# Low halves of the second weight ahead of the denominators on GpSimd, row maxima ahead of the quotient on VectorE, routing constants spread over five blocks

## The chip, the core and the metric

One NeuronCore of a Trainium2 chip runs the whole program. The metric is the device time of one launch in microseconds (us); less is better. The engines are called by the names of the profile: PE (TensorE, matmuls), PEld (its weight loads), DVE (VectorE), ACT (ScalarE), POOL (GpSimd) and SP (SyncE, which issues most DMAs).

## What is computed

Three stages follow each other: windowed attention over 2 x 8 heads of 768 positions, a dense layer pair with a rational activation, and a mixture of eight experts with one expert for each token.

```python
# attention: B, H, S, D = 2, 8, 768, 64; 4 sink keys and a window of 128
scores = np.where(keep, scale * q @ k.T, -1e9)
a = np.exp(scores - max); a = a / (sum(a) + 1e-9)
x = (a @ v) as [1536 tokens, 512]
# dense pair, w_in [512, 2048], w_out [2048, 512]
h = x @ w_in
P = a[0] + a[1] * h + a[2] * h * h + a[3] * h * h * h
Q = 1.0 + abs(b[0]) * abs(h) + abs(b[1]) * h * h
x2 = (P / (Q + 1e-6)) @ w_out
# routing over E = 8 experts, capacity 384, F = 1024
logits = x2 @ w_gate;  expert = argmax(logits);  gate = softmax(logits)[expert]
out = gate * (relu(x2 @ w1[expert]) @ w2[expert])
```

## The kernel before

**Tiling.** The 1536 tokens are four groups of 384 (`GT`); a group passes through 16 blocks of 128 hidden columns (`FB`), so there are 64 blocks, numbered `i`. In block `i` PE runs `hidden(i)`, the first matrix product into the PSUM bank `sc_odd[i % 2]`, and `down(i - 2)`, which adds the block before the last one into the three `y` banks. Each product is made of three, with a high and a low half of both operands (`three`), so that w_lo, x_lo and g_lo are needed beside w_hi, x_hi and g_hi.

**The activation of a block** goes round three engines. ACT `magnitude(i)` writes |h| to `h_inv` (L1277). POOL `denominator(i)` makes the quadratic in two instructions (L704, L707). ACT `reciprocal(i)` does Ln and Exp (L1266, L1269) and waits for DVE's numerator ahead of the Exp. ACT `numerator(i)` (L1284) and DVE `numerator(i)` (L1544, L1546) make the cubic. DVE `refine(i)` (L1527, L1530) and `quotient(i)` (L1536) end it and signal `g_ready`. ACT `g_high(i)` (L1294) rounds it, and POOL `g_low(i)` (L712) makes the rest. `down(i)` waits for g_low, and `hidden(i + 2)` waits for `g_ready`, since refine uses the bank of h as its scratch.

**Attention inside the loop.** The first 16 of the 56 units of attention run ahead of the loop. The others run in pairs of steps ("rows") at the blocks listed in `ROWS`: in such a block PE turns the normalised probabilities of the pair (`turn`), multiplies by v (`values`), and computes the scores of the next pair (`score_pair`). In the block behind it DVE takes the maxima (`row_max`, L1466, four instructions), ACT the exponentials (`exponent`, L1208, four), and DVE normalises (`pair_inverse`, `normalize_pair`, L1491, L1493, L1502). ACT copies the turned pair out of PSUM (`pair_out`, L1236), and x_high and x_low take the outcome. A block behind a row block is one for which `after_row(i)` holds. The rows stand at 1, 3, 6, 8, 11, 13, then every second block from 15 to 29, then 31, 34, 37, 40, 43 and 46.

**Weights.** 32 chunks of weights (16 of w_in, 16 of w_out) are loaded by SP into stage slots, rounded to w_hi by POOL, ACT (even chunks of w_out) or DVE (odd ones), and POOL makes w_lo (`weight_low`, L695). `down(i)` needs the low half of chunk 16 + i.

**Routing of a finished group** runs in pieces beside the blocks of the next one: `TAIL_OF` says in which block PE and DVE do which piece in the PSUM banks `sc_even`, which the scores use too, so PE waits there until the maxima of the last scores are taken; `NEXT_OF` says in which block DVE does which of its own pieces. The constants for it are made by POOL in block 16 (`route_consts`).

**What sets the order.** Every engine runs its instructions in the order in which its block of code writes them, and waits on semaphores; the loops over `i` of the five engines are written by hand.

## Time and profile before

| | |
|---|---|
| median of 3 runs | 464.37 us (463.1 to 467.37) |
| the profiled execution itself | 460.35 us, of which the span of instructions is 458.6 us |
| PE busy | 417.9 us, 91% |
| DVE busy | 330.6 us, 72% |
| ACT busy | 276.9 us, 60% |
| POOL busy | 273.7 us, 60% |
| granted TensorE clock, mean | 0.983 |
| largest shares of the chain that ended last | PE 39%, DVE 24%, ACT 16%, POOL 13% |

The span runs from the first to the last instruction. Busy time of an engine is the time in which one of its instructions runs. Idle time is shown with what released the engine. The chain that ended last is followed back from the last instruction, at each step to what released it.

### The profile page before, as it was taken

The numbers are of one execution on the slowest core, as the hardware profiler recorded it, in microseconds if no ns is written. First come the engines' busy times: TensorE is split into PE (matmuls) and PEld (weight loads), VectorE is DVE, ScalarE is ACT, GpSimd is POOL, SyncE is SP. The second block draws the span as 40 slices with busy tenths as digits, with TensorE's granted clock in tenths as the row PEclk, the third lists the DMA queues.
The fourth block names the chain that finished last, engine by engine and source line by source line (L and its number), as shares of the span: only waits on it lengthen the run. The fifth ranks groups of instructions, "written<-read, shape, count | busy, mean of one in ns | idle before, by whom it ended". The sixth has DMA issues, their size and how long they took to land.

```text
span 458.6 us, 8268 instructions
## 1 busy us (share of the span) xinstructions
PE 417.9 (91%) x2690; PEld 348.9 (76%) x2691; DVE 330.6 (72%) x918; ACT 276.9 (60%) x700; POOL 273.7 (60%) x297
## 2 busy tenths in 40 slices
PE   8998699799998699999788999999979999999994
PEld 5667587677877587878667787888768888879973
DVE  3876676777775778778777877787977598973355
ACT  6997566656665666764665766666457667673300
POOL 7994569668777355444544554554458966668301
PEclk9999889899999899999999999999999999999999
DMA  7993233941321312211021122000053300004001
GB/s 219 357 288 95 70 102 83 324 109 58 93 82 36 111 55 58 57 55 50 6 58 55 27 98 56 13 1 1 0 184 115 94 24 24 0 1 138 1 24 48
DMA packets 30075, 37.49 MB, mean 82 GB/s; under 512 B 3536, under 2 KB 21968, under 8 KB 30032
## 3 DMA queue, kind: packets, MB, share of 16 engines
q1 hardware_dynamic: 29552, 35.39, 25.3%
q0 software_dynamic: 480, 1.57, 1.0%
q8 instruction: 22, 0.36, 0.3%
q14 instruction: 21, 0.17, 0.1%
HBM read 29.87 MB, written 7.08 MB: 81 GB/s over the span
## 4 chain that ended last, share of the span: by engine, by line
PE 39%; DVE 24%; ACT 16%; POOL 13%; issue 7%; POOLq 0%; DVEq 0%; ACTq 0%
PE y L829 15%; PE sc_odd L829 13%; PE sc_even L829 7%; ACT prob L1208 7%; POOL h_den L704 6%; POOL h_den L707 5%; DVE h_den L1527 4%; DVE h_num L1536 4%; DVE sc_odd L1530 4%; ACT h_inv L1266 3%; ACT sc_odd L1269 2%; DVE h_num L1546 2%; ACT h_inv L1277 2%; DVE h_num L1544 2%; POOL w_lo L695 1%
## 5 line engine op out<-in xcount | busy, mean ns | idle before, releaser
L704 POOL TENSOR_SCALAR h_den<-h_inv,coef 128x384 f32<-128x384 f32 x64 | 57.1, 892 | 84.9 <-ACT h_inv L1277 84.6
L712 POOL TENSOR_TENSOR g_lo<-h_num,g_hi 128x384 fp32r<-128x384 f32 x64 | 65.0, 1016 | 60.7 <-ACT g_hi L1294 60.7
L829 PE MATMUL sc_odd<-x_hi,w_hi 128*128 128x384 f32 x256 | 89.0, 348 | 3.9 <-DVE h_num L1536 3.2
L829 PE MATMUL y<-w_hi,g_hi 128*128 128x512 f32 x192 | 81.0, 422 | 10.7 <-POOL w_lo L695 9.7
L829 PE MATMUL sc_odd<-x_hi,w_lo 128*128 128x384 f32 x256 | 86.4, 337 | 0.0
L829 PE MATMUL sc_odd<-x_lo,w_hi 128*128 128x384 f32 x256 | 85.9, 336 | 0.0
L1527 DVE SCALAR_TENSOR_TENSOR h_den<-h_den,coef,sc_odd 128x384 f32<-128x384 f32 x64 | 39.2, 612 | 53.2 <-ACT sc_odd L1269 53.0
L829 PE MATMUL y<-w_hi,g_lo 128*128 128x512 f32 x192 | 77.1, 402 | 0.0
L829 PE MATMUL y<-w_lo,g_hi 128*128 128x512 f32 x192 | 76.9, 400 | 0.0
L1266 ACT ACTIVATE h_inv<-h_den,coef 128x384 f32<-128x384 f32 x64 | 39.4, 615 | 52.9 <-POOL h_den L707 52.0
L707 POOL TENSOR_TENSOR h_den<-h_den,h_inv 128x384 f32<-128x384 f32 x64 | 68.1, 1064 | 5.3
L1294 ACT CAST g_hi<-h_num 128x384 fp32r<-128x384 f32 x64 | 33.0, 515 | 62.7 <-DVE h_num L1536 62.6
L829 PEld LDWEIGHTS sc_odd<-x_hi,w_hi 128*128 128x128 f32 x256 | 48.0, 188 | 11.1 <-DVE h_num L1536 4.3
L1208 ACT ACTIVATE prob<-prob,neg_max 112x244 f32<-112x244 f32 (+1 forms) x112 | 52.9, 476 | 3.8 <-DVE neg_max L1466 3.7
L829 PEld LDWEIGHTS y<-w_hi,g_hi 128*128 128x128 f32 x192 | 37.3, 194 | 18.9 <-issue 11.8
L829 PEld LDWEIGHTS sc_odd<-x_lo,w_hi 128*128 128x128 f32 x256 | 48.1, 188 | 1.4
L829 PEld LDWEIGHTS sc_odd<-x_hi,w_lo 128*128 128x128 f32 x256 | 48.0, 188 | 0.0
L829 PEld LDWEIGHTS y<-w_hi,g_lo 128*128 128x128 f32 x192 | 37.0, 193 | 8.5
L1284 ACT ACTIVATE h_num<-sc_odd,coef 128x384 f32<-128x384 f32 x64 | 42.7, 668 | 0.0
L829 PEld LDWEIGHTS y<-w_lo,g_hi 128*128 128x128 f32 x192 | 37.3, 194 | 6.0
L1546 DVE SCALAR_TENSOR_TENSOR h_num<-h_num,coef,sc_odd 128x384 f32<-128x384 f32 x64 | 39.3, 614 | 2.3
L1536 DVE SCALAR_TENSOR_TENSOR h_num<-h_num,coef,sc_odd 128x384 f32<-128x384 f32 x64 | 39.3, 614 | 2.3
(247 smaller groups left out, 777.0 us busy)
## 6 DMA issues: line engine op xcount, KB each, us to landing
qk<-ah SPq DMA_DIRECT2D x40, 178.0 KB, 2.9
stage<-wh SPq DMA_DIRECT2D x26, 256.0 KB, 3.3
vs<-ah SPq DMA_DIRECT2D x48, 128.0 KB, 2.8
sw<-w SPq DMA_DIRECT2D x16, 256.0 KB, 2.9
result<-zeros SPq DMA_DIRECT2D x1, 3072.0 KB, 13.3
x_dram<-x2s SPq DMA_DIRECT2D x12, 256.0 KB, 2.4
spare<-wh SPq DMA_DIRECT2D x6, 256.0 KB, 4.3
qk_spare<-ah SPq DMA_DIRECT2D x8, 178.0 KB, 4.3
```

Of the source, the lines that this page charges most:

```text
L704: nc.gpsimd.tensor_scalar(h_den[:, s], u, coef[:, AB + 1:AB + 2], coef[:, AB:AB + 1], ALU.mult, ALU.add).then_inc(lin_ready, 1)
L707: nc.gpsimd.tensor_tensor(h_den[:, s], h_den[:, s], u, ALU.mult).then_inc(den_ready, 1)
L712: nc.gpsimd.tensor_tensor(g_lo[:, s], h_num[:, s], g_hi[:, s], ALU.subtract).then_inc(glo_ready, 1)
L829: return nc.tensor.matmul(dst, lhsT, rhs, start=start, stop=stop)
L1208: last = nc.scalar.activation(prob[0:QT, s % PROBS, h, 0:n], prob[0:QT, s % PROBS, h, 0:n], ACT.Exp, bias=neg_max[0:QT, s % PROBS, h:h + 1 ...
L1266: nc.scalar.activation(h_inv[:, s], h_den[:, s], ACT.Ln, bias=coef[:, C_ONE:C_ONE + 1]).then_inc(ln_ready, 1)
L1284: nc.scalar.activation(h_num[:, s], hidden_bank(i)[:, 0:GT], ACT.Identity, bias=coef[:, NA + 2:NA + 3], scale=coef[:, NA + 3:NA + 4]).then ...
L1294: nc.scalar.copy(g_hi[:, s], h_num[:, s]).then_inc(ghi_ready, 1)
L1527: v.scalar_tensor_tensor(h_den[:, s], h_den[:, s], coef[:, C_ONE:C_ONE + 1], r, ALU.add, ALU.mult).then_inc(err_ready, 1)
L1530: v.scalar_tensor_tensor(r, h_den[:, s], 2.0, r, ALU.subtract, ALU.mult).then_inc(rec_ready, 1)
L1536: v.scalar_tensor_tensor(h_num[:, s], h_num[:, s], coef[:, NA:NA + 1], hidden_bank(i)[:, 0:GT], ALU.add, ALU.mult).then_inc(g_ready, 1)
L1546: v.scalar_tensor_tensor(h_num[:, s], h_num[:, s], coef[:, NA + 1:NA + 2], h, ALU.add, ALU.mult).then_inc(num2_ready, 1)
```

## The change

The code of PE and SP is the same; the tables that steer them are edited, and the order of work on POOL, ACT and DVE is changed.

- POOL: `weight_low(16 + i - 1)` stands at the start of block `i` instead of behind its denominator; the low halves of chunks 16 and 17 and the high half of chunk 17 (which DVE made in block 2) are made ahead of the loop. `g_low(i - 1)` stands ahead of `denominator(i)` in the blocks behind a row as before, but no longer in block 2 (`quick`). `route_consts` is cut into five parts for blocks 17 to 21.
- DVE: `row_max` stands ahead of `refine` and `quotient` in all blocks behind a row (before, in block 2 alone). `normalize_pair` moves to the block ahead of the row that uses it; where rows are two blocks apart that is the same block.
- ACT: in a block behind a row the exponentials come first, then x_high, then g_high (before: g_high, x_high, exponentials). `pair_out` comes ahead of ACT's numerator.
- Tables: the last rows stand at 31, 34, 37, 39, 42 and 45; some pieces of routing move by one block; the first gathers of the experts come one block later.

```diff
-ROWS = [1, 3, 6, 8, 11, 13, *range(FB - 1, 2 * FB - 1, 2), *range(2 * FB - 1, 3 * FB, 3)]
+ROWS = [1, 3, 6, 8, 11, 13, *range(FB - 1, 2 * FB - 1, 2), 31, 34, 37, 39, 42, 45]
...
-NEXT_OF = {25: (0, [4]), 27: (0, [5, 7]), 29: (0, [8]), 30: (0, [9]), 31: (0, [10]),
-           41: (1, [4]), 42: (1, [5]), 44: (1, [7]), 45: (1, [8]), 46: (1, [12]), 47: (1, [9, 10])}
+NEXT_OF = {24: (0, [4]), 26: (0, [5, 7]), 28: (0, [8]), 30: (0, [9]), 32: (0, [10]),
+           41: (1, [4]), 43: (1, [5]), 44: (1, [7, 8]), 46: (1, [12]), 47: (1, [9, 10])}
...
+CONSTS_AT = [FB + 1 + k for k in range(5)]
...
+def quick(i):
+    return i > 2 and after_row(i)
...
         for s in range(SPLIT_FIRST):
             weight_high(s)
             weight_low(s)
+        weight_low(FB)
+        weight_high(FB + 1)
+        weight_low(FB + 1)
         pool.wait_ge(coef_ready, 3)

         for i in range(NI):
-            if i >= 2 and after_row(i):
+            if 3 <= i <= FB:
+                weight_low(FB + i - 1)
+            if quick(i):
                 g_low(i - 1)
             denominator(i)
-            if i == 1:
-                weight_low(FB)
-            if i >= 1 and not (i >= 2 and after_row(i)):
+            if i >= 1 and not quick(i):
                 g_low(i - 1)
-            if 2 <= i <= FB:
-                weight_low(FB + i - 1)
...
-            if i == FB:
-                route_consts()
+            if i in CONSTS_AT:
+                route_consts(CONSTS_AT.index(i))
...
-            if after_row(i):
-                g_high(i - 1)
-                x_high(TURN_OF[i - 1])
             if i - 1 in SCORE_OF:
                 for s in steps_of(SCORE_OF[i - 1]):
                     exponent(s)
+            if after_row(i):
+                x_high(TURN_OF[i - 1])
+            if quick(i):
+                g_high(i - 1)
             if i != 1:
                 magnitude(i)
...
+            elif i in TURN_OF:
+                pair_out(TURN_OF[i])
             numerator(i)
...
-            if i == 2:
-                for s in steps_of(SCORE_OF[1]):
+            if i - 1 in SCORE_OF:
+                for s in steps_of(SCORE_OF[i - 1]):
                     row_max(s)
             if i >= 1:
                 refine(i - 1)
                 quotient(i - 1)
-            if i - 1 in SCORE_OF and i > 2:
-                for s in steps_of(SCORE_OF[i - 1]):
-                    row_max(s)
             if after_row(i):
                 x_low(TURN_OF[i - 1])
+            if i > 1 and i + 1 in TURN_OF:
+                pair_inverse(TURN_OF[i + 1])
+                normalize_pair(TURN_OF[i + 1])
             if i in TAIL_OF:
                 tail_out(*TAIL_OF[i])
-            if i - 1 in SCORE_OF:
-                pair_inverse(SCORE_OF[i - 1])
-                normalize_pair(SCORE_OF[i - 1])
```

How the rows of three engines stand, before and after (the line numbers of the changed kernel are 11 to 17 higher).

POOL, at the start of the loop, kernel before: the last chunk ahead of the loop, the denominators of blocks 0 and 1, and block 2.

```order
L684 CAST w_hi<-spare 128x512
L695 TENSOR_TENSOR w_lo<-spare,w_hi 128x512
L704 TENSOR_SCALAR h_den<-h_inv,coef 128x384
L707 TENSOR_TENSOR h_den<-h_den,h_inv 128x384
L704 TENSOR_SCALAR h_den<-h_inv,coef 128x384
L707 TENSOR_TENSOR h_den<-h_den,h_inv 128x384
L695 TENSOR_TENSOR w_lo<-stage,w_hi 128x512
L712 TENSOR_TENSOR g_lo<-h_num,g_hi 128x384 x2
L704 TENSOR_SCALAR h_den<-h_inv,coef 128x384
L707 TENSOR_TENSOR h_den<-h_den,h_inv 128x384
L695 TENSOR_TENSOR w_lo<-stage,w_hi 128x512
L704 TENSOR_SCALAR h_den<-h_inv,coef 128x384
```

The same place, changed kernel.

```order
L695 CAST w_hi<-spare 128x512
L710 TENSOR_TENSOR w_lo<-spare,w_hi 128x512
L710 TENSOR_TENSOR w_lo<-stage,w_hi 128x512
L695 CAST w_hi<-stage 128x512
L710 TENSOR_TENSOR w_lo<-stage,w_hi 128x512
L719 TENSOR_SCALAR h_den<-h_inv,coef 128x384
L722 TENSOR_TENSOR h_den<-h_den,h_inv 128x384
L719 TENSOR_SCALAR h_den<-h_inv,coef 128x384
L722 TENSOR_TENSOR h_den<-h_den,h_inv 128x384
L727 TENSOR_TENSOR g_lo<-h_num,g_hi 128x384
L719 TENSOR_SCALAR h_den<-h_inv,coef 128x384
L722 TENSOR_TENSOR h_den<-h_den,h_inv 128x384
```

The two low halves and one high half of w_out stand ahead of the first denominator, and g_low(1), the second of the pair before, stands behind the denominator of block 2.

DVE, block 9, behind the row of block 8, kernel before: the refinement and quotient of block 8, the maxima of the next pair (one of four shown, the others are like it), then the normalisation and the numerator.

```order
L1527 SCALAR_TENSOR_TENSOR h_den<-h_den,coef,sc_odd 128x384
L1530 SCALAR_TENSOR_TENSOR sc_odd<-h_den,sc_odd 128x384
L1536 SCALAR_TENSOR_TENSOR h_num<-h_num,coef,sc_odd 128x384
L1466 ISA prob,neg_max<-sc_even,masks 112x244
L1466 ISA neg_max 112x1
...
L1516 TENSOR_TENSOR x_lo<-turned,x_hi 128x2x112
L1491 TENSOR_SCALAR row_eps<-row_sum 112x4
L1493 RECIPROCAL row_inv<-row_eps 112x4
L1502 TENSOR_TENSOR prob<-prob,row_inv 112x4x244
L1544 TENSOR_TENSOR h_num<-h_num,sc_odd 128x384
L1546 SCALAR_TENSOR_TENSOR h_num<-h_num,coef,sc_odd 128x384
```

The same place, changed kernel.

```order
L1483 ISA prob,neg_max<-sc_even,masks 112x244
L1483 ISA neg_max 112x1
...
L1544 SCALAR_TENSOR_TENSOR h_den<-h_den,coef,sc_odd 128x384
L1547 SCALAR_TENSOR_TENSOR sc_odd<-h_den,sc_odd 128x384
L1553 SCALAR_TENSOR_TENSOR h_num<-h_num,coef,sc_odd 128x384
L1533 TENSOR_TENSOR x_lo<-turned,x_hi 128x2x112
L1561 TENSOR_TENSOR h_num<-h_num,sc_odd 128x384
L1563 SCALAR_TENSOR_TENSOR h_num<-h_num,coef,sc_odd 128x384
```

The maxima stand ahead of the refinement, and the normalisation is gone from this block: the next row is block 11, so it stands in block 10.

ACT, block 9, kernel before: Ln and Exp of block 8, then g_high, x_high, the exponentials and |h|.

```order
L1266 ACTIVATE h_inv<-h_den,coef 128x384
L1269 ACTIVATE sc_odd<-h_inv 128x384
L1294 CAST g_hi<-h_num 128x384
L1248 CAST x_hi<-turned 128x2x112
L1208 ACTIVATE prob,row_sum<-prob,neg_max 112x244 x4
L1277 ACTIVATE h_inv<-sc_odd 128x384
L1284 ACTIVATE h_num<-sc_odd,coef 128x384
```

The same place, changed kernel.

```order
L1282 ACTIVATE h_inv<-h_den,coef 128x384
L1285 ACTIVATE sc_odd<-h_inv 128x384
L1224 ACTIVATE prob,row_sum<-prob,neg_max 112x244 x4
L1264 CAST x_hi<-turned 128x2x112
L1310 CAST g_hi<-h_num 128x384
L1293 ACTIVATE h_inv<-sc_odd 128x384
L1300 ACTIVATE h_num<-sc_odd,coef 128x384
```

g_high has moved behind the exponentials and stands straight ahead of |h| of block 9.

## Rows read from the trace of the kernel before

**Rows 1.** Page, part 1: busy time, share of the span, instructions.

```profile
PE 417.9 (91%) x2690; PEld 348.9 (76%) x2691; DVE 330.6 (72%) x918; ACT 276.9 (60%) x700; POOL 273.7 (60%) x297
```

**Rows 2.** Page, part 5: a group's busy time, mean ns | idle before, releaser.

```profile
L704 POOL TENSOR_SCALAR h_den<-h_inv,coef 128x384 f32<-128x384 f32 x64 | 57.1, 892 | 84.9 <-ACT h_inv L1277 84.6
L712 POOL TENSOR_TENSOR g_lo<-h_num,g_hi 128x384 fp32r<-128x384 f32 x64 | 65.0, 1016 | 60.7 <-ACT g_hi L1294 60.7
...
L707 POOL TENSOR_TENSOR h_den<-h_den,h_inv 128x384 f32<-128x384 f32 x64 | 68.1, 1064 | 5.3
```

**Rows 3.** Waits: engine and line, releaser: us in all, times, longest.

```profile
PE y L829 <- POOL w_lo L695: 9.7, 8, 2.3
```

**Rows 4.** Timeline, blocks 1 to 4: start, duration, instruction, idle time before it.

```profile
45.85 0.40 DVE L1466 CUSTOM_DVE_ANT_0 prob<-sc_even,masks 112x244 f32<-112x244 f32 x1
...
47.18 0.61 DVE L1527 SCALAR_TENSOR_TENSOR h_den<-h_den,coef,sc_odd 128x384 f32<-128x384 f32 x1
...
48.41 0.61 DVE L1536 SCALAR_TENSOR_TENSOR h_num<-h_num,coef,sc_odd 128x384 f32<-128x384 f32 x1
...
49.72 0.50 ACT L1208 ACTIVATE prob<-prob,neg_max 112x244 f32<-112x244 f32 x1
...
51.66 0.47 ACT L1277 ACTIVATE h_inv<-sc_odd 128x384 f32<-128x384 f32 x1
...
52.20 1.17 DVE L1502 TENSOR_TENSOR prob<-prob,row_inv 112x976 f32<-112x976 f32 x1
...
52.23 2.02 POOL L704 TENSOR_SCALAR h_den<-h_inv,coef 128x384 f32<-128x384 f32 x1 [1.56 <-ACT h_inv L1277]
...
54.34 1.00 POOL L707 TENSOR_TENSOR h_den<-h_den,h_inv 128x384 f32<-128x384 f32 x1
...
56.70 0.77 PE L829 MATMUL y<-w_hi,g_hi 128*128 128x512 f32 x1 [2.28 <-POOL w_lo L695]
...
57.02 0.67 POOL L704 TENSOR_SCALAR h_den<-h_inv,coef 128x384 f32<-128x384 f32 x1 [0.46 <-ACT h_inv L1277]
...
62.88 0.44 PE L829 MATMUL sc_odd<-x_hi,w_hi 128*128 128x384 f32 x1
```

**Rows 5.** Windows: stretch, its length, PE, PEld, DVE, ACT, POOL busy, clock, DMA.

```profile
56.70:60.88 4.18, 4.18 (x11) 2.85 (x11) 4.04 (x8) 3.10 (x6) 3.54 (x4) 0.50 0.27 63
65.00:67.20 2.20, 2.20 (x12) 1.81 (x11) 1.82 (x4) 1.83 (x5) 1.34 (x1) 1.00 0.48 165
154.10:157.60 3.50, 3.50 (x12) 2.85 (x12) 2.94 (x6) 1.58 (x6) 2.29 (x2) 0.63 0.03 9
```

**Rows 6.** Timeline, blocks 16 to 18: routing constants and what follows.

```profile
143.14 0.47 ACT L1277 ACTIVATE h_inv<-sc_odd 128x384 f32<-128x384 f32 x1
...
143.21 0.18 POOL L663 IOTA W<- 128x24 f32 x1
...
146.78 0.12 POOL L679 MEMSET gate_s<- 128x27 f32 x1
...
147.18 0.67 POOL L704 TENSOR_SCALAR h_den<-h_inv,coef 128x384 f32<-128x384 f32 x1 [0.28 <-POOL gate_s L679]
...
153.40 1.12 PE L949 MATMUL sc_even<-ident,x2s 128*128 128x128 f32 x4 [3.85 <-DVE neg_max L1466]
```

**Rows 7.** Windows, as in group 5: two times three row periods.

```profile
164.40:201.40 37.00, 36.98 (x263) 30.68 (x260) 28.33 (x72) 24.81 (x63) 18.77 (x18) 1.00 0.19 52
201.40:242.20 40.80, 35.08 (x234) 29.30 (x233) 31.54 (x90) 24.34 (x63) 19.12 (x18) 1.00 0.17 47
```

**Rows 8.** Waits of PE, 201 to 257 us.

```profile
PE sc_even L829 <- DVE neg_max L1466: 4.9, 3, 1.9
```

**Rows 9.** Waits of PE, 257 to 345 us.

```profile
PE sc_odd L829 <- DVE h_num L1536: 1.7, 2, 1.1
PE sc_even L829 <- DVE rhs_r L1630: 1.7, 1, 1.7
PE sc_odd L829 <- DVE x_lo L1516: 0.7, 1, 0.7
```

More of the change, by code:

```diff
@@ L659, in _, with route_consts @@
         pool.sem_inc(ident_made, 1)
[L661 removed]
+        def route_consts(part):
             loose = dict(allow_small_or_imprecise_dtypes=True)
[L663 to L680 removed]
@@ new lines, in route_consts @@
+            if part == 0:
+                link(nc.gpsimd.iota(W8[:], [[0, GTILES], [-1, E]], base=E, channel_multiplier=0, **loose))
+                link(nc.gpsimd.iota(E_col[:], [[0, GTILES], [CE, E]], base=0, channel_multiplier=0, **loose))
+                link(nc.gpsimd.iota(iota_b[:], [[1, P]], base=0, channel_multiplier=0, **loose))
+            elif part == 1:
+                link(nc.gpsimd.iota(iota_c[:], [[1, COLS]], base=0, channel_multiplier=0, **loose))
+                link(nc.gpsimd.iota(tile_id[:], [[P, TT]], base=-N, channel_multiplier=0, **loose))
+                link(nc.gpsimd.iota(part_id[:], [[0, 1]], base=0, channel_multiplier=1, **loose))
+            elif part == 2:
+                link(nc.gpsimd.iota(table_f[:, 4, :], [[1, ER]], base=-1, channel_multiplier=0, **loose))
+                link(nc.gpsimd.iota(rank_id[:], [[1, ER], [0, ER]], base=0, channel_multiplier=0, **loose))
+                link(nc.gpsimd.memset(earlier[:], 1.0))
+            elif part == 3:
+                link(nc.gpsimd.affine_select(earlier[:], earlier[:], [[1, ER], [-1, ER]], ALU.is_gt, 0.0, base=0, channel_multiplier=0))
+                link(nc.gpsimd.memset(ones[:], 1.0))
+                link(nc.gpsimd.affine_select(before[:], ones[:], [[1, P]], ALU.is_gt, 0.0, base=0, channel_multiplier=-1))
+            else:
+                link(nc.gpsimd.memset(carry[:], 0.0))
+                link(nc.gpsimd.memset(ids_sum[:], 0.0))
+                link(nc.gpsimd.memset(gate_s[:], 0.0))
+                pool.sem_inc(r_consts, 1)
@@ L687, in weight_low @@
             dst = slice(c * CHUNK, (c + 1) * CHUNK)
-            if c < FB:
+            if c < SPLIT_FIRST:
                 pool.wait_ge(split_pool, c + 1)
+            elif c == FB + 1:
+                pool.wait_ge(split_pool, SPLIT_FIRST + 1)
+            elif c < FB:
+                pool.wait_ge(split_pool, c + 2)
             elif c % 2:
-                pool.wait_ge(split_dve, (c - FB) // 2 + 1)
+                pool.wait_ge(split_dve, (c - FB) // 2)
             else:
@@ L1375, in _ @@
                 out_of_psum(FIRST + 1)
+            elif i in TURN_OF:
+                pair_out(TURN_OF[i])
             numerator(i)
-            if i in TURN_OF and i > 1:
-                pair_out(TURN_OF[i])
-            if i >= 1 and not after_row(i):
+            if i == 0:
+                exponent(FIRST + 1)
+                sum_eps(FIRST + 1)
+            if i >= 1 and not quick(i):
                 g_high(i - 1)
@@ L1792, in _ @@
                 quotient(i - 1)
-            if i - 1 in SCORE_OF and i > 2:
-                for s in steps_of(SCORE_OF[i - 1]):
-                    row_max(s)
             if after_row(i):
                 x_low(TURN_OF[i - 1])
+            if i > 1 and i + 1 in TURN_OF:
+                pair_inverse(TURN_OF[i + 1])
+                normalize_pair(TURN_OF[i + 1])
             if i in TAIL_OF:
                 tail_out(*TAIL_OF[i])
-            if i - 1 in SCORE_OF:
-                pair_inverse(SCORE_OF[i - 1])
-                normalize_pair(SCORE_OF[i - 1])
-            if i == 2:
-                weight_high(FB + 1)
             numerator(i)
-            if 1 < i < FB and i % 2:
+            if i == 0:
+                row_inverse(FIRST + 1)
+                normalize(FIRST + 1)
+            if 2 < i < FB and i % 2:
                 weight_high(FB + i)
```

28 lines of the change are left out of this document (3 added, 25 removed).

## The prediction

> **What bounds the kernel now.** I read the page first: PE is busy 417.9 of 458.6 us [rows 1]. That is nearly all, so a gain can only come out of the 40.7 us in which it stands still or out of the stretches in which its clock is low. Next I read the groups of instructions, for POOL. Its three instructions of a block (0.89, 1.06 and 1.02 us) have long idle times before them, 84.6 us before the first and 60.7 before the last, both released by ACT [rows 2]. So POOL has room, but it is a link in a ring: |h| (ACT), denominator (POOL), Ln and Exp (ACT), refinement and quotient (DVE), g_high (ACT), g_low (POOL). Third, the waits of PE: 9.7 us in eight waits for the low half of a weight [rows 3]. All of them are in the first group of 16 blocks, where POOL makes that half behind the denominator.
>
> Fourth, the timeline behind the first row, to see whether such a wait is alone on the path [rows 4]. DVE takes the maxima from 45.85 to 47.18, when it starts the refinement; the quotient ends at 49.02; the exponentials start at 49.72, behind it, since g_high stands ahead of them on ACT; |h| starts at 51.66, the normalisation at 52.20, the denominator at 52.23 and 54.34, and the low half comes behind it. PE starts `down(1)` at 56.70 after a wait of 2.28, and its nine matmuls last until 60.88 at half the clock (0.50), where the next such set takes 2.20 at 1.00 [rows 5]. `hidden(4)` starts at 62.88. Two things lie on the path here: the order of ACT, and the low half.
>
> Fifth, the stretch of the routing constants: POOL makes them from 143.21 to 146.90 while |h| of block 17 is there from 143.61; its denominator starts at 147.18, and PE waits 3.85 us until 153.40 [rows 6], after which it runs at 0.63 of the clock for 3.50 us [rows 5]. Last, the windows of the second group: PE is busy 36.98 of 37.00 us over three row periods (12.33 each), while the next three take 40.8 (13.6 each) [rows 7], with 4.9 us of waits for maxima around them [rows 8]. So from 164 to 201 us PE itself is the bound and nothing can be won; elsewhere the ring is.
>
> **The change, part by part.**
>
> *The first row (blocks 1 to 4).* The exponentials need only the maxima, so they can start at about 47.2 instead of 49.72. They take 1.94 us (49.72 to 51.66), x_high about 0.4 and |h| 0.47, so |h| is out at 50.1; the normalisation follows the quotient (49.02), x_low and the sums, at about 50.1 instead of 52.20. POOL then has the denominator, still together with the normalisation, so 2.02 + 1.00 again: 53.1. Its g_low(1), which stood ahead, now stands behind: 54.1. Both low halves that PE needs are made before the loop. `down(1)` starts at 54.1 instead of 56.70, 2.6 us earlier; and with a shorter standstill its nine matmuls take 2.20 instead of 4.18, 2.0 more. Sum 4.6 (bounds: 2.6 if the clock still falls, 5.3 if g_low is not late). The cover of the three moved POOL instructions is its idle time ahead of the first denominator, about as long as they are; without that cover they cost block 0 up to 1 us, which the wait of Exp for the numerator hides.
>
> *The seven other waits for low halves.* 9.7 less 2.3 is 7.4 us, and I count none of it. The order of POOL between two denominators is the same as before, only with the next chunk, so the ring gets no faster; PE was early at each of these places, and without the wait for the low half it waits for a quotient or a normalisation. Bounds: 0 and 7.4. What is queued behind the new place of the low half are g_low and the denominator; they would wait if a high half came late, but in the old trace no low half of w_out waited for one.
>
> *The ring in a block behind a row.* Before, from the end of the quotient to the end of the denominator: 49.02 to 55.34, 6.3 us [rows 4]. After: g_high 0.6, g_low 1.0, denominator 0.67 + 1.06, and the normalisation, 1.17, which still meets POOL somewhere: 4.5. In front of the quotient the maxima are added, 1.3 (45.85 to 47.18): 5.8. That is 0.5 less for each row. Nearest rows for the meeting are the denominator at 52.23, 2.02 us beside the normalisation, and that at 57.02, 0.67 alone. Bounds: 4.5 + 1.3 - 1.2 if they do not meet, 4.5 + 1.3 + 1.2 if they meet twice, so from 1.7 less to 0.7 more for a row. The Trainium skill (SBUF - State Buffer, Who interferes with whom) says that a VectorE instruction with two SBUF inputs contends with a GpSimd one that reads SBUF, and that the second to issue blocks fully until the first is done. By that rule g_low, which starts first, would hold back the normalisation; the ring would come to the same 4.5, but in the rows three blocks apart the normalisation moves to meet other POOL work (a rival, below).
>
> With five more rows up to block 15, of which the two with two blocks between them and the next gain least because a late weight chunk now meets the normalisation, I take 0.7 for the stretch (bounds: -3.5 to +8).
>
> *The constants.* Cut in five, each part is about 0.75 us in POOL's idle time. The denominator of block 17 can start when |h| is there (143.61) instead of 147.18: 3.5 us. The wait of 3.85 goes with it, and with it most of the slow clock (3.50 against 2.20, 1.3): I take 1.0 of that. Sum 4.5 (bounds 2 and 5.1).
>
> *The second group from 201 to 257 us.* The 13.6 us of a row period are the ring plus DVE's routing pieces, which stood between numerator and refinement of the row block. Moved to the block behind the row they stand where DVE waits for Exp, and `pair_out` ahead of the numerator lets PE's scores start earlier by one ACT instruction. The period can fall to PE's own 12.33: 40.8 - 37.0 = 3.8. I take 3.5 (bounds 0, and 8.7 if the 4.9 of maxima comes on top).
>
> *From 257 to 345 us.* The waits are 1.7 for quotients, 1.7 for a routing product that now has two blocks and not one, and 0.7 for the last x_low, whose row comes a block earlier: 4.1 [rows 9]. I take half, 2.0 (bounds -1 and 4.1). Behind 345 us nothing on the path is touched; the gathers that come one block later have blocks of idle to land in.
>
> **Sum**: 4.6 + 0.7 + 4.5 + 3.5 + 2.0 = 15.3 us. Against the profiled execution's own 460.35 that gives 445.0. The median of the runs shown is 464.37, 4.0 above the profiled one; if the changed kernel stands so too, its median is 464.37 - 15.3 = 449.
>
> **The rivals.**
>
> *A smaller gain.* The normalisation, moved one block ahead of its row where rows are three blocks apart, meets the denominator or the low half of the plain block, and that block is then the late one; 1.2 us for each of some six such rows, and no gain behind 257 us: 464.4 - 15.3 + 7 + 2, about 457. For it: the 2.02 beside 0.67 [rows 4], which is what each meeting costs. Against it: PE has slack of a block in a stretch of three. The sentence from the skill above is the rule for it; by it the time would be that 457.
>
> *Not faster.* The path is full of waits that hide one another: PE's 9.7 us were all slack, and the constants' 3.5 are taken back by PE's own 12.33 us period. Then only some 3 us at the first row stay: 461. For it: seven of eight waits I count at nothing myself. Against it: PE's whole queue stands still at 153.40, and time won there stays won, since from 164 on PE runs without a gap.
>
> *Slower.* In a row block the quotient now comes behind the maxima, g_high behind the quotient, |h| behind g_high, and g_low in front of the denominator. If POOL is held twice (g_low and the denominator, each by 1.2) and DVE's numerator is late behind the normalisation as well, the distance from quotient to denominator plus maxima is 7.3 or more instead of 6.3: 1.0 for each of some 17 rows is 17 us against the 9.1 us of the first row and the constants: 464.4 + 8, about 472. It decides from 6.3 + 9.1 / 17 = 6.8 us up. For it: the new ring is one link longer at every row. Against it: the exponentials, 1.94 us, leave it.
>
> *A larger gain.* If the seven waits for low halves were on the path, 7.4 us more: 442.
>
> **How the numbers follow.** Forecast 0.50 (444 to 453), smaller gain 0.23, larger 0.08, not faster 0.10, slower 0.09. About 1%, 4.6 us, is what a measurement of this kernel can tell from no change. Faster by over 1% (under 459.7): 0.50 + 0.23 + 0.08 = 0.81; within 1%: 0.10; slower: 0.09. The range holds the forecast, the larger and the smaller gain: 442 to 460.
>
> **What would show it.** Right: `down(1)` starts near 54 and at the full clock; no PE wait for a low half; no wait of PE near 145 us; row periods near 12.3 us through the whole second group; the exponentials ahead of the quotient's end in each row block. Wrong: PE waits for quotients or normalisations of the same length in place of those for low halves, a POOL g_low of 2 us beside the normalisation followed by a held denominator, or the time between the ends of two quotients over 13 us.

## The result, and the profile after

The changed kernel takes 439.99 us (median of 4 runs, 439.61 to 440.45), the kernel before in the same comparison 463.74 us (4 runs, 459.96 to 467.37). The ratio is 0.9514, 95% interval 0.9455 to 0.9574: 22.5 us less. The prediction was 449.0 with a range from 442 to 460. The sign held and the size did not: the time is 2 us below the range, so below the forecast case (444 to 453) and below the 442 of the larger gain. Here and below a time is the median of all runs of a kernel, while a ratio leaves out its slow runs, those 1.5% or more above its fastest. The profiled execution of the changed kernel took 440.2 us, its span 438.5 against 458.6, which is 20.1 us less where the sum had 15.3.

The page, part 1, and the three POOL groups of part 5, after (they answer to [rows 1, 2]):

```profile
PE 411.6 (94%) x2690; PEld 345.3 (79%) x2691; DVE 335.2 (76%) x917; ACT 278.2 (63%) x700; POOL 272.2 (62%) x298
...
L727 POOL TENSOR_TENSOR g_lo<-h_num,g_hi 128x384 fp32r<-128x384 f32 x64 | 75.8, 1184 | 67.1 <-ACT g_hi L1310 67.0
...
L719 POOL TENSOR_SCALAR h_den<-h_inv,coef 128x384 f32<-128x384 f32 x64 | 45.0, 703 | 56.0 <-ACT h_inv L1293 53.9
...
L722 POOL TENSOR_TENSOR h_den<-h_den,h_inv 128x384 f32<-128x384 f32 x64 | 66.8, 1043 | 5.3
```

The time that POOL spends beside DVE has moved: the denominator's first half fell from 892 to 703 ns, g_low rose from 1016 to 1184 (means of one). The waits of PE after (answer to [rows 3, 8, 9]):

```profile
PE sc_odd L845 <- DVE h_num L1553: 4.8, 6, 1.1
PE sc_even L845 <- issue: 3.3, 5, 1.1
PE y L845 <- POOL g_lo L727: 2.2, 3, 0.9
PE sc_odd L845 <- issue: 2.0, 1, 2.0
```

No wait of PE for `w_lo` is left of the 9.7 us, and from `hidden(20)` to `hidden(34)` none for maxima. The timeline of blocks 1 to 4 after (answers to [rows 4]):

```profile
46.35 0.41 DVE L1483 CUSTOM_DVE_ANT_0 prob<-sc_even,masks 112x244 f32<-112x244 f32 x1
...
47.13 0.50 ACT L1224 ACTIVATE prob<-prob,neg_max 112x244 f32<-112x244 f32 x1
...
48.92 0.61 DVE L1553 SCALAR_TENSOR_TENSOR h_num<-h_num,coef,sc_odd 128x384 f32<-128x384 f32 x1
...
49.31 0.48 ACT L1293 ACTIVATE h_inv<-sc_odd 128x384 f32<-128x384 f32 x1
...
49.90 0.67 POOL L719 TENSOR_SCALAR h_den<-h_inv,coef 128x384 f32<-128x384 f32 x1 [2.93 <-ACT h_inv L1293]
...
50.16 1.43 DVE L1519 TENSOR_TENSOR prob<-prob,row_inv 112x976 f32<-112x976 f32 x1
...
50.65 1.82 POOL L722 TENSOR_TENSOR h_den<-h_den,h_inv 128x384 f32<-128x384 f32 x1
...
53.48 0.50 PE L845 MATMUL y<-w_hi,g_hi 128*128 128x512 f32 x1 [0.70 <-POOL g_lo L727]
...
57.67 0.44 PE L845 MATMUL sc_odd<-x_hi,w_hi 128*128 128x384 f32 x1
```

The exponentials start at 47.13, ahead of the quotient, |h| at 49.31, and `down(1)` at 53.48, where 54.1 was forecast. The windows after (answer to [rows 5, 7]): the nine matmuls of `down(1)`, three row periods from `hidden(20)` on, and two periods from `hidden(28)` to `hidden(32)`.

```profile
53.48:55.90 2.42, 2.42 (x11) 1.77 (x13) 2.15 (x4) 2.27 (x5) 2.34 (x3) 1.00 0.08 15
151.41:188.29 36.88, 36.88 (x263) 30.72 (x261) 29.61 (x81) 25.60 (x65) 21.04 (x28) 1.00 0.19 53
199.75:222.85 23.10, 22.95 (x156) 19.59 (x154) 20.15 (x54) 16.22 (x43) 12.39 (x13) 1.00 0.19 55
```

The routing constants after (answer to [rows 6]; a part stands behind g_low):

```profile
136.43 0.67 POOL L719 TENSOR_SCALAR h_den<-h_inv,coef 128x384 f32<-128x384 f32 x1 [1.69 <-ACT h_inv L1293]
...
139.41 0.18 POOL L670 IOTA W<- 128x24 f32 x1
...
140.90 0.66 PE L965 MATMUL sc_even<-ident,x2s 128*128 128x128 f32 x4
```

Where the 20.1 us come from is read from the start of `hidden(i)` in both timelines. The two middle columns are the start of the block that ends the stretch; the stretches are near those of the prediction, not the same.

| stretch | starts before, us | starts after, us | gained in the stretch | predicted |
|---|---|---|---|---|
| first row, to hidden(4) | 62.88 | 57.67 | 5.2 | 4.6 |
| to hidden(18) | 147.17 | 138.39 | 3.6 | 0.7 |
| constants, to hidden(20) | 164.43 | 151.41 | 4.2 | 4.5 |
| second group, to hidden(34) | 254.26 | 233.10 | 8.1 | 3.5 |
| to hidden(63) | 405.25 | 385.13 | -1.0 | 2.0 |

### The profile page after: what moved, and what is told of

It is laid out like the page before. It is cut to its first block, busy times and chain, and to the rows that moved or that the text cites. A ratio compares the mean times of both kernels' runs of the same rounds, so it can differ in the third digit from the quotient of the medians.

```text
span 438.5 us, 8271 instructions
## 1 busy us (share of the span) xinstructions
PE 411.6 (94%) x2690; PEld 345.3 (79%) x2691; DVE 335.2 (76%) x917; ACT 278.2 (63%) x700; POOL 272.2 (62%) x298
## 4 chain that ended last, share of the span: by engine, by line
PE 31%; DVE 22%; POOL 20%; issue 14%; ACT 11%; POOLq 0%; DVEq 0%; ACTq 0%
PE y L845 11%; PE sc_odd L845 10%; POOL g_lo L727 8%; PE sc_even L845 6%; POOL h_den L722 5%; DVE h_num L1553 4%; POOL w_lo L710 4%; DVE h_den L1544 3%; DVE sc_odd L1547 3%; POOL h_den L719 3%; ACT prob L1224 3%; ACT h_inv L1282 2%; ACT sc_odd L1285 2%; DVE h_num L1561 2%; PE turned L845 2%
## 5 line engine op out<-in xcount | busy, mean ns | idle before, releaser
L727 POOL TENSOR_TENSOR g_lo<-h_num,g_hi 128x384 fp32r<-128x384 f32 x64 | 75.8, 1184 | 67.1 <-ACT g_hi L1310 67.0
L845 PE MATMUL y<-w_hi,g_hi 128*128 128x512 f32 x192 | 79.0, 411 | 2.7 <-POOL g_lo L727 2.2
L719 POOL TENSOR_SCALAR h_den<-h_inv,coef 128x384 f32<-128x384 f32 x64 | 45.0, 703 | 56.0 <-ACT h_inv L1293 53.9
L845 PE MATMUL y<-w_hi,g_lo 128*128 128x512 f32 x192 | 75.6, 394 | 0.0
L845 PE MATMUL y<-w_lo,g_hi 128*128 128x512 f32 x192 | 75.3, 392 | 0.0
L722 POOL TENSOR_TENSOR h_den<-h_den,h_inv 128x384 f32<-128x384 f32 x64 | 66.8, 1043 | 5.3
L845 PEld LDWEIGHTS y<-w_hi,g_hi 128*128 128x128 f32 x192 | 36.1, 188 | 9.6 <-POOL g_lo L727 3.0
L1561 DVE TENSOR_TENSOR h_num<-h_num,sc_odd 128x384 f32<-128x384 f32 x64 | 35.2, 549 | 11.0 <-ACT h_num L1300 10.8
L1285 ACT ACTIVATE sc_odd<-h_inv 128x384 f32<-128x384 f32 x64 | 31.8, 496 | 16.7 <-DVE h_num L1563 13.3
L1553 DVE SCALAR_TENSOR_TENSOR h_num<-h_num,coef,sc_odd 128x384 f32<-128x384 f32 x64 | 39.4, 615 | 2.3
```

Source lines behind the costliest of these rows:

```text
L719: nc.gpsimd.tensor_scalar(h_den[:, s], u, coef[:, AB + 1:AB + 2], coef[:, AB:AB + 1], ALU.mult, ALU.add).then_inc(lin_ready, 1)
L722: nc.gpsimd.tensor_tensor(h_den[:, s], h_den[:, s], u, ALU.mult).then_inc(den_ready, 1)
L727: nc.gpsimd.tensor_tensor(g_lo[:, s], h_num[:, s], g_hi[:, s], ALU.subtract).then_inc(glo_ready, 1)
L845: return nc.tensor.matmul(dst, lhsT, rhs, start=start, stop=stop)
L1285: nc.scalar.activation(hidden_bank(i)[:, 0:GT], h_inv[:, s], ACT.Exp, scale=-1.0).then_inc(inv0_ready, 1)
L1553: v.scalar_tensor_tensor(h_num[:, s], h_num[:, s], coef[:, NA:NA + 1], hidden_bank(i)[:, 0:GT], ALU.add, ALU.mult).then_inc(g_ready, 1)
```

## The experiments

"Old" is the order of the kernel before, "new" that of the changed one. Each kernel was compared with the kernel before on the same chip. "Above" or "below the changed kernel" is the difference of two medians that were not measured side by side; where a profiled run can tell more, the start of `hidden(i)` is given. One edit of the change is not in the list that stands ahead of the prediction: in block 0 the exponentials and the normalisation of one unit of attention (`FIRST + 1`) come behind the numerators. The changed kernel and all variants of it have this edit, and no run tries it alone.

**Each part alone, in the kernel before.** The low halves:

```diff
+            if 3 <= i <= FB:
+                weight_low(FB + i - 1)
             denominator(i)
-            if 2 <= i <= FB:
-                weight_low(FB + i - 1)
```

> The kernel before with one part of the change alone: POOL makes each low half of w_out a block earlier (two low halves and one high half ahead of the loop). Theory of the prediction (the seven later waits for low halves are slack, only the first is on the path): 2.3 us of wait and 2.0 of slow clock at the first row go, 4 us less than before, and PE's other waits change their name but keep their length. Rival (the low halves are on the path everywhere): 9.7 us of waits and 3.4 us of slow clock go, 12 to 13 us less.

Measured: 460.06 us, ratio 0.995 (0.9915 to 0.9985): 2 us, half of what was expected. From `hidden(1)` to `hidden(4)` its trace takes 22.4 us against 24.8 before.

The constants (`if i in CONSTS_AT: route_consts(...)` for `if i == FB: route_consts()`):

> The kernel before with only the routing constants cut into five parts for blocks 17 to 21. Theory: PE's wait of 3.85 us ahead of block 18 and the slow clock behind it go, 3.5 to 5 us less. Rival (the ring of maxima and exponentials holds PE there anyway, the constants are hidden): less than 1 us.

Measured: 455.8 us, 0.9856 (0.9801 to 0.991). `hidden(i)` is some 0.7 us early from block 0 to block 18, before the edit can act, and 4.6 from block 24 to the end: 3.9 us were won at the constants and stayed won.

The order on DVE and ACT with g_high and g_low (`quick`):

```diff
+            if i - 1 in SCORE_OF:
+                for s in steps_of(SCORE_OF[i - 1]):
+                    row_max(s)
             refine(i - 1)
             quotient(i - 1)
...
-            if after_row(i):
-                g_high(i - 1)
-                x_high(TURN_OF[i - 1])
...
+            if after_row(i):
+                x_high(TURN_OF[i - 1])
+            if quick(i):
+                g_high(i - 1)
```

> The kernel before with only the order in the blocks behind a row changed: maxima ahead of refinement and quotient on DVE, exponentials ahead of x_high and g_high on ACT, g_low(1) behind the denominator of block 2. Normalisation, pair_out, low halves, constants and tables stay. Theory of the prediction: 0.5 us less for each row where PE is not the bound, with the first row 5 to 8 us less. Rival one (PE's waits for the maxima of the last scores ahead of a routing product, 4.9 us from 201 to 257 us and 3.85 us at block 18, go too, since the maxima come 1.8 us earlier): 10 to 14 less. Rival two (the ring is longer by g_low and g_high): slower by 5 or more.

Measured: 452.39 us, 0.9759 (0.9695 to 0.9822), the largest single part: some 11 us by the ratio where 5 to 8 were expected.

The tables (rows, pieces of routing, first gathers):

> The kernel before with only the tables changed: rows at 39, 42, 45, routing pieces in other blocks, gathers a block later. Theory: the routing pieces leave the path of the second group, 3 to 4 us less there, and 2 less behind 257 us. Rival (the pieces only help once the maxima come first, since DVE's order holds the ring): under 1 us there; the closer rows at 37, 39 and 42, 45 cost something, 1 us more.

Measured: 458.33 us, 0.9913 (0.9886 to 0.994), some 4 us.

**Each part taken back, in the changed kernel.**

> The changed kernel with POOL's low halves of w_out put back behind the denominators (and the high half of chunk 17 back on DVE in block 2). Theory (low halves are slack in the old order): with the faster ring PE comes to them earlier, 4 to 6 us more than the changed kernel. Rival (they are on the path everywhere): 10 or more. If both this and the part alone give under 2 us, the low halves don't matter.

Measured: 442.52 us, 0.9642 (0.957 to 0.9714), 2.5 above the changed kernel. The waits of PE for low halves are back:

```profile
L840 PE MATMUL y<-w_hi,g_hi 128*128 128x512 f32 x192 | 79.0, 412 | 10.8 <-POOL w_lo L706 9.4
```

Of these 9.4 us little reaches the end. `hidden(4)` starts 5.1 us ahead of before all the same, `hidden(18)` 2.0 us behind the changed kernel, `hidden(20)` 0.7 behind, `hidden(63)` 1.1. So with the new order the low halves do nothing for the first row. One reason shows at `hidden(2)`: it starts 1.5 us earlier in this kernel, without the three instructions ahead of the loop that the prediction took as covered.

> The changed kernel with all routing constants made in block 16 again. Theory: 3.5 to 5 us more than the changed kernel. Rival (with the new order there is slack for them): under 1 us.

Measured: 443.09 us, 0.9613 (0.9569 to 0.9657), 3.1 above. The profiled run is 1.4 us late at block 0 already, and loses 1.9 between `hidden(18)` and `hidden(20)`.

> The changed kernel with the old order in the blocks behind a row: refinement and quotient ahead of the maxima, g_high and x_high ahead of the exponentials. Theory (0.5 us for each row and the first row): 5 to 8 us more. Rival (the maxima hold the banks that routing shares with the scores, and the exponentials stand on the path of the whole second group): 10 to 14 more, with PE's waits for maxima back.

Measured: 458.42 us, 0.9941 (0.9908 to 0.9974): 18.4 above, more than either theory had.

> The changed kernel with the old tables: rows at 40, 43, 46 and routing pieces in the old blocks. Theory: 3.5 to 5.5 us more, in the row periods of the second group and at block 48. Rival (the second group's 8 us came from the new order of the maxima alone): 1 us more or even less, since the changed kernel lost 1 us behind 257 us.

Measured: 449.71 us, 0.977 (0.9731 to 0.9809): 9.7 above, where 3.5 to 5.5 were expected. By the ratios the four parts alone add up to 5.2% of the time, the four taken back cost 9.1%, and the change brings 4.9%. Some parts are worth more beside others; order and tables are the largest two, so both were tried without the rest:

> The kernel before with two parts together: the new order behind a row (maxima first, exponentials first) and the new tables. Low halves, constants, normalisation and pair_out stay old. Alone the two were worth 11.1 and 4.0 us. Theory (the order takes the exponentials out of the ring, and only then do the routing pieces, if they stand between numerator and maxima, set its length): more than the sum, 18 to 20 us less than before, with row periods near 11.6 us in the stretch from block 28 to 32. Rival (the two are independent): 15 less.

Measured: 444.24 us, 0.9609 (0.9536 to 0.9682), 3.9% where the two alone add up to 3.3%. The intervals of the ratios are wide enough to hold both figures; the traces tell them apart. Between `hidden(20)` and `hidden(34)` the order alone gains 1.8 us, the tables alone 1.6, both together 7.6.

*Why they need each other.* VectorE's timeline around row 29, changed kernel (quotient, first maximum, next two quotients):

```profile
209.27 0.61 DVE L1553 SCALAR_TENSOR_TENSOR h_num<-h_num,coef,sc_odd 128x384 f32<-128x384 f32 x1
...
210.92 0.41 DVE L1483 CUSTOM_DVE_ANT_0 prob<-sc_even,masks 112x244 f32<-112x244 f32 x1
...
213.49 0.61 DVE L1553 SCALAR_TENSOR_TENSOR h_num<-h_num,coef,sc_odd 128x384 f32<-128x384 f32 x1
...
220.97 0.61 DVE L1553 SCALAR_TENSOR_TENSOR h_num<-h_num,coef,sc_odd 128x384 f32<-128x384 f32 x1
```

The same with the old tables, where seven pieces of routing (the first is shown) stand in front of the maxima:

```profile
212.21 0.61 DVE L1553 SCALAR_TENSOR_TENSOR h_num<-h_num,coef,sc_odd 128x384 f32<-128x384 f32 x1
...
213.86 0.61 DVE L1624 TENSOR_TENSOR r_col<-r_base,r_j 128x3 f32<-128x3 f32 x1
...
215.70 0.41 DVE L1483 CUSTOM_DVE_ANT_0 prob<-sc_even,masks 112x244 f32<-112x244 f32 x1
...
218.26 0.61 DVE L1553 SCALAR_TENSOR_TENSOR h_num<-h_num,coef,sc_odd 128x384 f32<-128x384 f32 x1
```

Between the ends of quotients 28, 29 and 30, in the kernel before and in the three runs with the order alone, the tables alone and both:

| order, tables | 28 to 29 | 29 to 30 | period |
|---|---|---|---|
| old, old (before) | 4.73 | 9.17 | 13.90 |
| new, old | 6.05 | 7.44 | 13.49 |
| old, new | 3.60 | 9.16 | 12.76 |
| new, new | 4.29 | 7.44 | 11.73 |

The new order takes 1.7 us out of the second interval, but puts the maxima into the first, where they add 1.3 if the pieces stand there and 0.7 if not. The tables give 1.1 in the old order and 1.8 in the new. The last period is bounded by PE and not by this ring: in the changed kernel, with 11.7 as well, PE is busy 22.95 of the 23.10 us of two periods (window above).

**Half of the order.** The maxima ahead of the quotient, but g_high and x_high ahead of the exponentials:

> The changed kernel with ACT's old order behind a row alone: g_high and x_high ahead of the exponentials (DVE keeps maxima first), and g_low(1) ahead of the denominator of block 2. Theory: the exponentials wait for the quotient again, which now comes behind the maxima, so the 1.9 us of exponentials are back in the ring in front of |h|, and the normalisation behind them: 1.5 us for each row where PE has no slack, 10 to 20 more than the changed kernel. Rival (ACT's order is covered by PE's own time): under 3 more.

Measured: 472.55 us, 1.0213 (1.0141 to 1.0285), 32.6 above the changed kernel. And the exponentials first, but the maxima behind the quotient:

> The changed kernel with DVE's old order alone: refinement and quotient ahead of the maxima (ACT keeps exponentials first). Theory: the exponentials wait for the maxima, which wait for the quotient, and g_high and |h| come behind the exponentials: the ring gets the maxima, the exponentials and g_high in a line, 10 to 20 more. Rival (one of the two orders is enough): under 3 more.

Measured: 478.86 us, 1.0341 (1.0211 to 1.0471), 39 above. Both cost far more than the 10 to 20 us expected, and each half alone is slower than the old order in the same kernel (458.42, the changed kernel with the order taken back). Three distances from the timelines say where it goes: from the end of a quotient to the end of the next denominator (blocks behind rows 17 to 29), and between the ends of quotients 28, 29 and 30.

| kernel | time | quotient to denominator | 28 to 29 | 29 to 30 | period |
|---|---|---|---|---|---|
| before | 463.7 | 6.0 | 4.7 | 9.2 | 13.9 |
| changed | 440.0 | 4.4 | 4.2 | 7.5 | 11.7 |
| its order taken back | 458.4 | 6.0 | 3.6 | 9.2 | 12.8 |
| exponentials behind g_high | 472.6 | 6.0 | 4.2 | 9.2 | 13.4 |
| maxima behind quotient | 478.9 | 7.2 | 3.6 | 10.3 | 13.9 |
| g_high, g_low late (below) | 430.8 | 3.3 | 4.2 | 6.3 | 10.5 |

The exponentials ahead of g_high take 1.6 us out of the way to the denominator, and the maxima ahead of the quotient cost 0.6 in the first interval: with the exponentials behind g_high only the cost is left. With the exponentials first and the maxima behind the quotient, maxima and exponentials both stand in front of |h|. The three kernels that differ from the changed one in this order alone have periods that are longer by 1.1, 1.7 and 2.2 us and times that are longer by 18.4, 32.6 and 38.9: 17 to 19 times the period, and there are twenty rows behind the first. In the blocks whose row has no row two blocks ahead, the changed kernel has 3.4 from quotient to denominator, since the normalisation has left them.

**g_high and g_low late.** The ring's remaining links:

```diff
 def quick(i):
-    return i > 2 and after_row(i)
+    return False
```

> The changed kernel with g_high(i - 1) and g_low(i - 1) behind |h| and the denominator in every block behind a row, as they are in a plain block (the rule for block 2 everywhere). Theory: g_low takes 1.0 to 2.0 us of POOL ahead of the denominator and leaves the ring, so denominators come 1 to 1.4 us earlier behind a row; PE waits where it was the ring's turn, 2 to 5 us less than the changed kernel. Rival: down(i - 1) comes to wait for g_low, which is now behind the denominator: the same or up to 5 more.

Measured: 430.78 us (430.19 to 435.79), 0.9356 (0.9239 to 0.9473), 9.2 below the changed kernel, more than the 2 to 5 expected. The block of quotient 29 in the changed kernel, g_high, |h| and POOL:

```profile
214.14 0.52 ACT L1310 CAST g_hi<-h_num 128x384 fp32r<-128x384 f32 x1
214.56 0.49 ACT L1293 ACTIVATE h_inv<-sc_odd 128x384 f32<-128x384 f32 x1
214.73 1.97 POOL L727 TENSOR_TENSOR g_lo<-h_num,g_hi 128x384 fp32r<-128x384 f32 x1 [3.22 <-ACT g_hi L1310]
...
216.68 0.67 POOL L719 TENSOR_SCALAR h_den<-h_inv,coef 128x384 f32<-128x384 f32 x1
```

And the same block here:

```profile
207.19 0.49 ACT L1293 ACTIVATE h_inv<-sc_odd 128x384 f32<-128x384 f32 x1
...
207.78 1.68 POOL L719 TENSOR_SCALAR h_den<-h_inv,coef 128x384 f32<-128x384 f32 x1 [3.00 <-ACT h_inv L1293]
207.91 1.18 DVE L1519 TENSOR_TENSOR prob<-prob,row_inv 112x976 f32<-112x976 f32 x1
208.13 0.51 ACT L1310 CAST g_hi<-h_num 128x384 fp32r<-128x384 f32 x1
```

From |h| to the start of the denominator it is 0.6 us, not 2.1: what meets the normalisation now is the denominator itself. Nothing is won from `hidden(20)` to `hidden(28)`, where PE is the bound in both kernels; and while quotients 28 and 30 are 10.5 us apart now, `hidden(28)` to `hidden(30)` still takes 11.3, all of it PE's work. 6.2 us come between `hidden(4)` and `hidden(20)`, 3.0 between `hidden(28)` and `hidden(47)`. Which of the two links is the long one:

> The changed kernel with GpSimd's g_low behind the denominator in the blocks behind a row, ACT's g_high as changed. The run with both behind was 9.2 us below the changed kernel. Theory: g_low ahead of the denominator, 1.0 us alone and 2.0 beside the normalisation, is the link; g_high (0.4 us) ahead of |h| is the small one; then this run has 6 to 9 us of the 9.2, about 432. Rival: the wait for the quotient in front of g_high on ACT is the link, since |h| of the block waits behind it; then this run has under 3 us of it, 437 or more.

Measured: 436.65 us, 0.95 (0.9423 to 0.9577). One of its four runs took 442.94; the other three, 436.5 to 436.7, are 3.3 below the changed kernel. Neither theory: g_low late gives 3.3 of the 9.2, and g_high late, counted as the small one, 5.9 on top of it. What g_high gives without g_low was not run.

**The two moves not yet tried.**

> The changed kernel with the copy of the turned pair behind ACT's numerator again. Theory: the copy ahead of the numerator releases PE's scores one ACT instruction (0.5 us) earlier, which matters where the maxima of the next block are the first link of the ring, in the rows two blocks apart: 0 to 0.3 us for each of eight rows, 0 to 2.5 us above the changed kernel, and the loss behind block 34 does not change. Rival: the numerator, pushed back by the copy, is late for DVE behind 257 us, and this is the 1.0 us lost there; then the kernel is about 1 us quicker than the changed one.

Measured: 445.07 us, 0.9566 (0.9516 to 0.9616). The number misleads: the profiled run (447.2) lost 7 us at its start (last section), and a second run of the four, 447.34, is as long. Behind that start `hidden(i)` stays 7.0 us late from block 4 to block 63, within 0.6, and the shortest run, 440.68, agrees: the place of `pair_out` is worth nothing, and the gain that the prediction gave it in the second group isn't there.

```diff
-            if i > 1 and i + 1 in TURN_OF:
-                pair_inverse(TURN_OF[i + 1])
-                normalize_pair(TURN_OF[i + 1])
             if i in TAIL_OF:
                 tail_out(*TAIL_OF[i])
+            if i - 1 in SCORE_OF:
+                pair_inverse(SCORE_OF[i - 1])
+                normalize_pair(SCORE_OF[i - 1])
```

> The changed kernel with the normalisation back in the block behind its scores, behind x_low. Theory: what blocks 4 to 18 gained over the prediction (3.6 us where it had 0.7) is half the low halves (2.0, the run without them) and half the normalisation that left the block behind a row where rows stand three blocks apart; then hidden(18) starts 1 to 2 us later than in the changed kernel, the second group (rows two blocks apart, where the block is the same) differs by under 1 us, and the time is 1.5 us above the changed kernel's, about 441.5. Rival (the smaller gain of the prediction): the moved normalisation meets GpSimd's plain block and costs; then hidden(18) starts earlier and the time is below 440.

Measured: 439.83 us, 0.9521 (0.9488 to 0.9553), no difference in time. Its profiled run (444.65) has the late start too; behind that, at `hidden(4)`, it is 7.0 us late and at `hidden(63)` 4.4, and 2.2 of these 2.5 us lie behind block 34. The four other runs, 439.3 to 440.1, do not show that gain, and why is open. What happens there, changed kernel first (POOL g_low, normalisation, numerator, Exp of block 36):

```profile
250.74 1.02 POOL L727 TENSOR_TENSOR g_lo<-h_num,g_hi 128x384 fp32r<-128x384 f32 x1 [0.24 <-ACT g_hi L1310]
250.77 2.02 DVE L1519 TENSOR_TENSOR prob<-prob,row_inv 112x976 f32<-112x976 f32 x1
...
253.31 0.54 DVE L1561 TENSOR_TENSOR h_num<-h_num,sc_odd 128x384 f32<-128x384 f32 x1
...
254.59 0.50 ACT L1285 ACTIVATE sc_odd<-h_inv 128x384 f32<-128x384 f32 x1 [3.41 <-DVE h_num L1563]
```

and with the old place, the Exp of the same block:

```profile
258.24 0.49 ACT L1285 ACTIVATE sc_odd<-h_inv 128x384 f32<-128x384 f32 x1 [0.74 <-DVE h_num L1563]
```

With the new place the wait of Exp for the numerator is 3.41, with the old 0.74. Whether that is on the path was asked once more, with the shorter ring:

> The changed kernel with both edits that were tried alone: g_high and g_low behind |h| and the denominator in every block (430.78 alone), and the normalisation back in the block behind its scores (439.83 alone, but its trace lies 2.5 us below the changed one's behind the first row). Theory: where rows stand three blocks apart, the moved normalisation meets GpSimd's g_low in a plain block (2.02 us at 250.77) and holds back the numerator that Exp waits for; with g_low behind the denominator the meeting shifts but stays, so the old place is worth 1 to 2.5 us again and the time is 428.5 to 430. Rival: with g_low out of the way the meeting is gone, or the old place costs in the row's own block where DVE is the busiest; then the time is 431 or more.

Measured: 428.96 us (6 runs, 428.73 to 430.05), 0.9305 (0.9264 to 0.9346), 1.8 below the kernel with the late g_high and g_low alone. No run of the one reaches into those of the other, but they were not measured side by side, and the intervals of the two ratios overlap. The traces agree with the 1.8: from `hidden(34)` to `hidden(63)` this kernel gains 3.3 us on the kernel before, the other 1.5. It is the quickest version found: 32 to 34 us under the kernel before, 11 under the changed one.

## Why the prediction was wrong in size

*First row* (4.6 predicted, 5.2 measured): right to 0.6. The exponentials, |h| and `down(1)` came within 0.8 us of the times worked out, and the nine matmuls ran at the full clock in 2.42 us. The reasons hold in part. Beside the new order the low halves have no part in it, though alone, in the old order, they give 2.4 between `hidden(1)` and `hidden(4)`. And the length of the last standstill doesn't decide the clock: PE waits 2.31 us for the low half in the changed kernel without early low halves and 2.32 in the kernel with the order alone, and the granted clock of the nine matmuls is 1.00 (2.33 us) in the first and 0.56 (3.88 us) in the second. What decides it is open, so that the forecast 2.0 us came in full may be luck.

*Blocks 4 to 18* (0.7 and 3.6): the step that failed is "9.7 less 2.3 is 7.4 us, and I count none of it". Taking the low halves back costs 2.0 us in this stretch; they do hold the ring there, as the larger-gain rival said, for a quarter of its 7.4. But 1.3 of the 2.0 are regained at `hidden(20)`, so for the whole kernel "none of it" was nearly right: 1.1 in the trace, 2.5 between the medians. The other 1.5 is the new order: the kernel with it alone gains as much between blocks 4 and 18.

*The ring* (4.5 from quotient to denominator predicted, 4.4 measured): right, with g_low as the instruction that meets the normalisation, 1.97 us. What the order is worth for a row was mis-sized. The step "in front of the quotient the maxima are added, 1.3: 5.8. That is 0.5 less for each row" holds only where routing pieces stand in front of the maxima: 0.4 of the period with the old tables. With the new tables the maxima cost 0.6, and the period falls by 1.1, until PE's own work ends it. The 6.3 to compare with was block 2's; over rows 17 to 29 it is 6.0.

*The constants* (4.5 and 4.2): the number is right, the reason in part. The wait of 3.85 was released by the maxima [rows 6], and the new order alone gains 2.2 us between `hidden(18)` and `hidden(20)`. Taken back, the constants cost only 1.9 there. The prediction put the whole wait down to the constants, which is true only in the old order: alone they give 3.9.

*The second group* (3.5 and 8.1): the term that was mis-sized most. The failed step is "the period can fall to PE's own 12.33". The window it came from, 164 to 201 us, holds more of PE's work for the routing of the first group (the transposes and gate products of x2) than the periods behind it; there PE's own work is 11.5 for a period (199.75 to 222.85 for two), and the changed kernel reaches it. For the three periods counted as 40.8 less 37.0 the floor is 34.6, and the two blocks behind them gain another 1.8. The bound on the other side, 8.7, would have held the truth. And the sum took order and tables one after the other, where alone they gain 1.8 and 1.6 in this stretch and together 7.6.

*From 257 us* (+2.0 and -1.0): wrong in sign. The step "I take half" of the old waits had no mechanism. The smaller-gain rival had one, a normalisation of 2.02 us beside POOL that makes the numerator late, and it acts behind block 34. With the old place of the normalisation the stretch loses nothing in the trace: it gains 1.2, 2.2 more than in the changed kernel, and beside the late g_high and g_low 1.8 more. So the new place costs 2 us in the trace, not the rival's 7. In blocks 4 to 18 the old place is the better one too, by 0.6 us of trace. (That rival's sum, 464.4 - 15.3 + 7 + 2, is 458, not 457.)

*The median* (4.0 added): "if the changed kernel stands so too" failed. The profiled run of the changed kernel, 440.2, is its median. The runs of the kernel before spread over 9 us in all the comparisons (459.4 to 468.7), with mean clocks from 0.968 to 0.991; the four of the changed kernel lie within 0.8 us, at 0.988 to 0.997. Span and median together: the sum gave 445.0 for the profiled run, and 4.8 less is 440.2.

*The rivals.* "Not faster" fell with the 20.1 us that reached the end. The threshold of "slower", 6.8 us of quotient to denominator plus maxima in front, held in its sign: the two kernels with 7.3 (6.0 and 1.3) and 7.2 are slower than before by 2.1% and 3.4%, while the changed one has 5.7 (4.4 and 1.3). It does not size them, since the one with 7.2 is the slower. Either half of the new order is a loss, the whole a gain of 2.4%.

## What to carry to other kernels

Measure the distance between two fixed points of a ring in every block, and list what stands in it, up to a full turn: an instruction that is moved is worth what leaves the turn less what comes in, halves of a reordering can cost where the whole gains, and a wait that two changes would each remove must be counted once. A window in which an engine is 100% busy gives the floor of another stretch only if both hold the same work. Add the offset between profiled run and median only when it is known what makes it.

## What the runs showed of the hardware

*A start at half speed.* In 3 of the 18 traces (low halves alone, `pair_out` back, normalisation back) PE runs from 6 to 24 us at about half speed although the column of the granted clock says 1.00. Four matmuls of the scores, changed kernel, and the window around them:

```profile
18.35 0.67 PE L845 MATMUL sc_even<-qk 64*112 64x244 f32 x4
...
9.00:27.00 18.00, 16.95 (x174) 10.89 (x174) 14.69 (x77) 17.09 (x69) 16.95 (x20) 1.00 1.00 329
```

The kernel with the normalisation at its old place:

```profile
18.42 1.16 PE L845 MATMUL sc_even<-qk 64*112 64x244 f32 x4
...
9.00:27.00 18.00, 18.00 (x118) 10.92 (x117) 9.22 (x50) 11.20 (x47) 14.34 (x17) 1.00 0.77 250
```

Up to 6 us both are alike; then one gets fast and the other doesn't until about 24. It costs 7.0 us at `hidden(4)`, and whoever compares two single profiles must look for it first. What brings it on is open. No trace shows whether the runs of 467 us and more of the kernel before start so.

*Who is held when VectorE and GpSimd meet.* The Trainium skill (SBUF - State Buffer, Who interferes with whom) says that a two-input VectorE instruction contends with a GpSimd one that reads SBUF, and that in an exclusive lock the first to issue keeps the ports. At 250.74 above it is so: g_low began 0.03 us ahead and took 1.02, the normalisation 2.02. Over all traces, where the two met alone, g_low 7 ns or more ahead kept its 1.0 us 22 times of 22, and the normalisation took 1.7 to 2.0. Started together (within 4 ns, 26 times) or behind (46 times), g_low was the one held, up to 2.05 us, as in most row blocks of the changed kernel; the prediction had g_low start first there. At 207.78 the order does not tell: the denominator's first half began 0.13 ahead and took 1.68, the normalisation 1.18. This too is no single case: 18 times it began 6 to 127 ns ahead, and 18 times it was held (1.65 to 1.68 against 0.67). Where it began 0.2 us or more ahead, it kept its 0.67 and the normalisation took 1.2 to 1.5, as at 50.16. So the start in the profile predicts the loser for the one GpSimd instruction, and for the other only when the lead is long.

Even a VectorE instruction of 128x3 elements is held, in the kernel with g_high and g_low late:

```profile
210.52 1.02 POOL L727 TENSOR_TENSOR g_lo<-h_num,g_hi 128x384 fp32r<-128x384 f32 x1
210.54 1.02 DVE L1637 TENSOR_SCALAR r_sum<-r_sum 128x3 f32<-128x3 f32 x1
```

It takes 0.17 us in the changed kernel at 217.27.
